# RWKV rows written with channels on partitions, and the diagonal carried in the scores

## The edit

`attend` swaps its operands: values and state become stationary, 32 channels at a time, and scores and r become the moving side, with up to 128 steps. A row then comes out with its 384 channels on partitions, as 12 blocks of 32, and its transposes are gone. With 48 channels for a head and blocks of 32, the middle block of a head pair takes 16 channels of each head; the values and the state are laid out with zeros beside them so that both heads can be accumulated into it. The diagonal is written into the scores with one predicated copy, and no longer multiplied with the values. ScalarE copies one of a row's two PSUM banks out, and VectorE adds the other to it, where VectorE added twice. The transposes of the first two rows at the start are replaced by nothing, and of the eight filling matmuls around them three stay.

```diff
+XT = 32
+TAIL = D - XT
+VW = E2 + TAIL
...
 WORK = {0: [("last", 0, 0)], 1: [("turn_k", 0, 0)], 2: [("pair", 0, 1, 0)], 3: [("row_0", 0, 0)],
-        4: [("pair", 0, 1, 2)], 5: [("row_1", 0, 0)], 6: [("pair", 0, 1, 4)], 7: [("turn_x", 0, 0)],
+        4: [("pair", 0, 1, 2)], 5: [("row_1", 0, 0)], 6: [("pair", 0, 1, 4)], 7: [("split_x", 0, 0)],
         8: [("last", 0, 1)], 9: [("turn_k", 0, 1)], 10: [("pair", 1, 0, 0)], 11: [("row_0", 0, 1)],
-        12: [("pair", 1, 0, 2)], 13: [("row_1", 0, 1)], 14: [("turn_x", 0, 1)], 15: [("pair", 1, 0, 4)]}
-DIAGONAL = {1: [("values", 1, 1)], 7: [("keys", 2, 0), ("keys", 2, 1)], 8: [("bonus", 2, 0), ("bonus", 2, 1)],
-            9: [("sums", 2, 0)], 14: [("sums", 2, 1), ("values", 2, 0)]}
+        12: [("pair", 1, 0, 2)], 13: [("row_1", 0, 1)], 14: [("split_x", 0, 1)], 15: [("pair", 1, 0, 4)]}
+DIAGONAL = {6: [("values", 1, 1)], 7: [("keys", 2, 0)], 8: [("bonus", 2, 0)], 9: [("sums", 2, 0)], 10: [("keys", 2, 1)],
+            12: [("bonus", 2, 1)], 14: [("sums", 2, 1)], 15: [("values", 2, 0)]}
...
-        NR, NV, NA = GP * CH, GP * E2, GP * 2 * CH
+        NR, NV, NA = GP * CH, GP * VW + HALF, GP * 2 * CH
...
-        state = state_area[:, :, D:E2]
-
-
-        ynat = sb("ynat", [P, B, DM])
+        state = state_area[:, :, TAIL:TAIL + D]
+
+
+        ynat = sb("ynat", [P, 2, DM])
...
                 pe.wait_ge(masked[g], masked_after(k, g, ("level", NL - 1)))
+                pe.wait_ge(vd_ready[g], k + 1)
                 pe.wait_ge(v_in[g], k * 16 + 16)
                 if k < 2 and (k, b) not in ((0, 0), (0, 1)):
                     before = last_level_at(k, b)
                     pe.wait_ge(masked[before[1]], masked_after(before[0], before[1], ("level", before[2])))
 
-                def from_state(i, a, h):
-                    ps, j = slice(a * PAD, a * PAD + D), (b % 2) * HP + i
-                    whole = a == 1 and h == 0
-                    out = (y if a == 0 else y_low)[h * HALF:(h + 1) * HALF, i * E2 + (0 if whole else a * D):i * E2 + (a + 1) * D]
-                    mm(out, r_[g][ps, j * CH + h * HALF:j * CH + (h + 1) * HALF],
-                       state_area[ps, b * HP + i, 0 if whole else D:E2],
-                       start=i == 0, stop=i == HP - 1 and whole, skip_group_check=True)
-
-                def from_steps(i, a, s, h):
-                    j = (b % 2) * HP + i
-                    hs, n = slice(s * HALF, (s + 1) * HALF), a * GP + j
-                    scores = (near if s == h else cross)[g][hs, n * HALF:(n + 1) * HALF]
-                    last = mm((y if s == 0 else y_low)[h * HALF:(h + 1) * HALF, i * E2 + a * D:i * E2 + (a + 1) * D],
-                              scores, v_[g][hs, j * E2 + a * D:j * E2 + (a + 1) * D], start=k == 0 and i == a == 0,
-                              stop=i == HP - 1 and a == 1, skip_group_check=True)
-                    if i == HP - 1 and a == 1:
+                def x_tile(i, a, tail):
+                    return 3 * i + (1 if tail else 2 * a)
+
+                def out_of(bank, q, steps):
+                    return bank[q % 4 * XT:(q % 4 + 1) * XT, q // 4 * P:(q // 4 + 1) * P][:, steps]
+
+                def from_state(i, a, tail):
+                    ps, j, q = slice(a * PAD, a * PAD + D), (b % 2) * HP + i, x_tile(i, a, tail)
+                    first = (TAIL + XT if tail else TAIL) if a == 0 else (0 if tail else XT)
+                    mm(out_of(y if a == 0 else y_low, q, slice(0, CH)), state_area[ps, b * HP + i, first:first + XT],
+                       r_[g][ps, j * CH:(j + 1) * CH], start=q < 4, stop=False, skip_group_check=True)
+
+                def scores_of_half(a, j, s, whole):
+                    n = a * GP + j
+                    if s == 1 and not whole:
+                        return near[g][HALF:CH, n * HALF:(n + 1) * HALF]
+                    zeros = v_[g][HALF:CH, GP * VW:GP * VW + HALF]
+                    first = near[g][0:HALF, n * HALF:(n + 1) * HALF] if s == 0 else zeros
+                    step = NR if s == 0 else near[g].offset + n * HALF - v_[g].offset - GP * VW
+                    return bass.AP(first.tensor, first.offset, [first.ap[0], [step, 2], [1, HALF]])
+
+                def from_steps(i, a, s, tail):
+                    j, q = (b % 2) * HP + i, x_tile(i, a, tail)
+                    first = j * VW + ((XT if tail else 0) if a == 0 else (D if tail else D + XT))
+                    whole = s == 0 or a == 0 and not tail or k == 0 and not (a == 1 and tail)
+                    begins = q < 4 and (not (a == 1 and tail) if k == 0 else not tail and a != s)
+                    ends = q >= 8 and (not tail or a == 1)
+                    last = mm(out_of(y if s == 0 else y_low, q, slice(0 if whole else HALF, CH)),
+                              v_[g][s * HALF:(s + 1) * HALF, first:first + XT], scores_of_half(a, j, s, whole),
+                              start=begins, stop=ends, skip_group_check=True)
+                    if ends:
                         last.then_inc(y_filled, 1)
 
-                for i in range(HP + 1):
-                    if k > 0 and i < HP:
-                        from_state(i, 0, 0)
-                        from_state(i, 1, 1)
-                        from_state(i, 0, 1)
-                        from_state(i, 1, 0)
-                    if i:
-                        for a in range(2):
-                            from_steps(i - 1, a, 0, 0)
-                            from_steps(i - 1, a, 1, 1)
-                            from_steps(i - 1, a, 0, 1)
+                for i in range(HP):
+                    if k > 0:
+                        from_state(i, 0, False)
+                        from_state(i, 1, False)
+                        from_state(i, 0, True)
+                        from_state(i, 1, True)
+                    from_steps(i, 1, 0, False)
+                    from_steps(i, 0, 1, False)
+                    from_steps(i, 0, 0, True)
+                    from_steps(i, 0, 1, True)
+                    from_steps(i, 0, 0, False)
+                    from_steps(i, 1, 1, False)
+                    from_steps(i, 1, 0, True)
+                    from_steps(i, 1, 1, True)
...
-            def turn_x(k, b):
-
-                pe.wait_ge(y_copied, k * B + b + 1)
-                if k < 2 and (k, b) not in ((0, 0), (0, 1)):
-                    pe.wait_ge(state_ready, k * B + b + 1)
-                elif k >= 2:
-                    pe.wait_ge(state_ready, k * B + 2 * (b // 2) + 2)
-                for m in range(KT):
-                    last = nc.tensor.transpose(banks(k, b)[3][:, m * P:(m + 1) * P],
-                                               ynat[:, b, m * P:(m + 1) * P], ident[:, :])
-                last.then_inc(xt_filled, 1)
...
-            keep_busy(2)
-            turn_x(0, 0)
-            keep_busy(2)
-            turn_x(0, 1)
-            keep_busy(4)
+            keep_busy(3)
...
+            def second_y_of(k, b):
+
+                act.wait_ge(y_filled, 8 * (k * B + b + 1))
+                if k * B + b >= 2:
+                    act.wait_ge(xlo_ready, k * B + b - 1)
+                if k == 0 and b >= 2:
+                    act.wait_ge(w1_lo_ready, STAGE.index("y_1") + 1)
+                copy(ynat[:, b % 2, :], second_y_bank(k, b)[:, 0:DM]).then_inc(second_y_copied, 1)
+
             def x_hi_of(k, b):
-                act.wait_ge(xt_filled, k * B + b + 1)
+                act.wait_ge(y_copied, k * B + b + 1)
                 copy(x_hi[k % 2][:, :, b * CH:(b + 1) * CH],
-                     banks(k, b)[3][:, 0:DM].rearrange("p (m t) -> p m t", m=KT)).then_inc(xhi_ready, 1)
+                     ynat[:, b % 2, :].rearrange("p (m t) -> p m t", m=KT)).then_inc(xhi_ready, 1)
...
+                    if what in ("row_0", "row_1"):
+                        second_y_of(k, 2 * g + (what == "row_1"))
...
                 if what == "values":
                     dve.wait_ge(diagonal_ready[g], k + 1)
-                    dve.wait_ge(v_in[g], k * 16 + 16)
-                    dve.wait_ge(xt_filled, (k - 1) * B + 2 * g + 2)
-                    nc.vector.tensor_tensor(
-                        rows(ynat, g).rearrange("p b (h d) -> p (b h) d", d=D), v_[g].rearrange("p (n d) -> p n d", d=D),
-                        diagonal[:, g * 2 * H:(g + 1) * 2 * H, None].broadcast_to([P, 2 * H, D]),
-                        ALU.mult).then_inc(vd_ready[g], 1)
+                    dve.wait_ge(masked[g], masked_after(k, g, ("level", NL - 2) if k < 2 else stages(k, g)[0]))
+                    nc.vector.copy_predicated(
+                        near[g].rearrange("p (a j t) -> p a j t", a=2, j=GP),
+                        diagonal_mask.rearrange("p (a j t) -> p a j t", a=1, j=1).broadcast_to([P, 2, GP, HALF]),
+                        diagonal[:, g * 2 * H:(g + 1) * 2 * H].rearrange("p (j a t) -> p a j t", a=2, t=1)
+                        .broadcast_to([P, 2, GP, HALF])).then_inc(vd_ready[g], 1)
 
             def output(k, b):
 
```

(91 more changed lines are left out.)

40 lines of the change are left out of this document (16 added, 24 removed).

## What the kernel has to compute

```python
def _attn_ref(r, k, v, w, u) -> np.ndarray:      # 4 batches, 8 heads, 768 steps, head size 48, f32
    for t in range(S):
        kt, vt, rt, wt = (k[:, :, t], v[:, :, t], r[:, :, t], w[:, :, t])
        cur = np.einsum('bhd,bhe->bhde', u[None] * kt, vt)
        y[:, :, t] = np.einsum('bhd,bhde->bhe', rt, state + cur)
        state = wt[:, :, :, None] * state + np.einsum('bhd,bhe->bhde', kt, vt)
...
def reference(**kwargs):
...
    x = np.ascontiguousarray(attn_out.transpose(0, 2, 1, 3)).reshape(B * S, H * D)   # 3072 x 384
    x = _moe_ref(x=x, **moe_kwargs)         # g(x @ w_in) @ w_out, 384 -> 2048 -> 384
    return _moe2_ref(x=x, **moe2_kwargs)    # ELU(x @ w_in) @ w_out, 384 -> 2048 -> 384
```

## Where the time went without the edit

| | |
|---|---|
| time, median of 3 runs | 983.83 us (981.79 to 985.12) |
| profiled execution | 985.15 us, span 983.3 us |
| granted TensorE clock | 1.0 |
| TensorE matmul busy | 970.6 us (99%), 10618 instructions |
| VectorE busy | 589.3 us (60%) |
| ScalarE busy | 502.8 us (51%) |
| chain that ended last | PE 94%, DVE 4%, issue 1%, DMA 1% |

### Profiler output for the unedited kernel

How to read it: one execution, slowest core, us unless ns; L and a number is a source line. 1 busy time by engine, 2 the same in 40 slices (tenths; PEclk the granted TensorE clock), 3 DMA queues, 4 the chain that set the end, 5 groups by cost and what they waited for, 6 DMA issues and landing times.

```text
span 983.3 us, 24153 instructions
## 1 busy us (share of the span) xinstructions
PE 970.6 (99%) x10618; PEld 795.8 (81%) x10618; DVE 589.3 (60%) x919; ACT 502.8 (51%) x896; POOL 48.7 (5%) x44
## 2 busy tenths in 40 slices
PE   7999999999999999999999999999999999999998
PEld 5899997878788888888888888888888888888886
DVE  6888878898988788887434645334334334333332
ACT  3665555454554535454556766445454544544444
POOL 6930000000000000000000000000000000000000
PEclk9999999999999999999999999999999999999999
DMA  8732312202220221112050100000000000000000
GB/s 300 261 118 89 115 60 105 72 29 81 99 82 3 98 87 77 70 46 98 1 194 33 33 33 0 33 33 2 31 33 33 33 1 33 33 1 0 33 1 33
DMA packets 24840, 61.79 MB, mean 63 GB/s; under 512 B 2464, under 2 KB 7200, under 8 KB 24736
## 3 DMA queue, kind: packets, MB, share of 16 engines
q1 hardware_dynamic: 24736, 60.25, 17.5%
HBM read 50.80 MB, written 9.44 MB: 61 GB/s over the span
## 4 chain that ended last, share of the span: by engine, by line
PE 94%; DVE 4%; issue 1%; DMA 1%; ACT 0%; SPq 0%; ACTq 0%; DVEq 0%
PE down_banks L713 41%; PE work_banks L713 29%; PE first_up_bank L713 21%; DVE att L1286 1%; PE work_banks L832 1%; PE work_banks L912 1%; DMA att<-wT_dram 1%; DVE g_lo L1452 0%; DVE scratch L1476 0%; DVE att L1298 0%; DVE work_banks L1298 0%; DVE att L1268 0%; DVE ynat L1414 0%; DVE ynat L1411 0%; DVE att L1259 0%
## 5 line engine op out<-in xcount | busy, mean ns | idle before, releaser
L713 PE MATMUL down_banks<-g_hi,wout_lo 128*128 128x512 f32 (+1 forms) x624 | 244.1, 391 | 0.2 <-DVE g_lo L1452 0.2
L713 PE MATMUL down_banks<-g_hi,wout_hi 128*128 128x512 f32 (+1 forms) x624 | 235.4, 377 | 0.4 <-issue 0.4
L713 PE MATMUL down_banks<-g_lo,wout_hi 128*128 128x512 f32 (+1 forms) x624 | 235.3, 377 | 0.0
L1452 DVE TENSOR_TENSOR g_lo<-scratch,g_hi 128x512 fp32r<-128x512 f32 (+1 forms) x192 | 128.2, 668 | 109.8 <-ACT g_hi L1035 109.6
L1035 ACT CAST g_hi<-scratch 128x512 fp32r<-128x512 f32 (+1 forms) x192 | 116.1, 605 | 96.4 <-PE down_banks L713 72.1
L1135 ACT ACTIVATE scratch<-first_up_bank,consts 128x512 f32<-128x512 f32 (+1 forms) x88 | 57.2, 650 | 191.8 <-PE first_up_bank L713 109.0
L713 PEld LDWEIGHTS down_banks<-g_hi,wout_lo 128*128 128x128 f32 x624 | 117.3, 188 | 25.4 <-DVE g_lo L1452 0.3
L713 PEld LDWEIGHTS down_banks<-g_hi,wout_hi 128*128 128x128 f32 x624 | 117.3, 188 | 24.2 <-issue 0.8
L713 PEld LDWEIGHTS down_banks<-g_lo,wout_hi 128*128 128x128 f32 x624 | 117.6, 188 | 21.2
L1551 DVE SCALAR_TENSOR_TENSOR scratch<-scratch,work_banks 128x512 f32<-128x512 f32 x72 | 49.6, 688 | 133.4 <-ACT scratch L1207 133.4
L713 PE MATMUL first_up_bank<-x_hi,win_lo 128*128 128x512 f32 (+1 forms) x336 | 127.9, 381 | 1.5 <-DVE g_lo L1452 0.9
(11 more groups left out here) (128 smaller groups left out, 1140.3 us busy)
## 6 DMA issues: line engine op xcount, KB each, us to landing
att<-rT_dram SPq DMA_DIRECT2D x12, 512.0 KB, 4.6
att<-kT_dram SPq DMA_DIRECT2D x12, 512.0 KB, 3.8
att<-wT_dram SPq DMA_DIRECT2D x12, 512.0 KB, 5.6
r_nat<-rN_dram SPq DMA_DIRECT2D x12, 384.0 KB, 4.5
k_nat<-kN_dram SPq DMA_DIRECT2D x12, 384.0 KB, 5.1
att<-vN_dram SPq DMA_DIRECT2D x12, 384.0 KB, 5.8
x_dram<-r_nat SPq DMA_DIRECT2D x18, 256.0 KB, 2.4
ynat<-x_dram SPq DMA_DIRECT2D x6, 768.0 KB, 4.2
```

Source lines behind the costliest of these rows:

```text
L713: return nc.tensor.matmul(out, lhsT, rhs, start=start, stop=stop, **kw)
L1452: nc.vector.tensor_tensor(g_of(g_lo, F), sum_of(F), g_of(g_hi, F).bitcast(F32), ALU.subtract).then_inc(glo_ready, 1)
```

## On the chip

| | before | after |
|---|---|---|
| time, median | 984.17 us (6 runs, 981.79 to 986.88) | 992.71 us (6 runs, 992.03 to 994.34) |
| profiled execution, span | 983.3 us | 992.5 us |
| TensorE matmul busy, instructions | 970.6 us, 10618 | 972.5 us, 10925 |
| TensorE idle (span less busy) | 12.7 us | 20.0 us |

The account below looks back on a forecast made before the run. The prediction took TensorE to bound the kernel, with VectorE and ScalarE having slack. Transposes gave -9 us, rows +3 us and the start roughly zero: -6 us, so 978 us, range 966 to 998.

Parts of the forecast that it names:

- what a row costs: Attention rows of later tiles: 1.65 us estimated with 48 matmuls, where 1.53 us was measured with 40.
- That term: Added row time: 0.12 us for 20 rows, about 1 us for the first tile's four rows, 3 us in all.
- The strongest way to slower: Rows: 64x32 parts overlap no better or wait on the same part; 2.6 us a row, 999 us; slower overall 0.30.
- the 23 ns: Spacing of 64x64, 96-column instructions in rows: may already be the columns, four parts together passing 4.2 columns a ns.
- The other two terms: Transposes taken out of TensorE's line, 9 us off; the start, roughly even.
- The transposes: TensorE: 72 removed, 10.7 us busy; twelve pairs at 0.69 us make 8.3 us, with switching 9 us off.
- switching: TensorE at each of the twelve transpose pairs: about 0.1 us more saved for each.
- the start even: At the start a copy joins the chain where a transpose leaves it, so it roughly evens out.
- VectorE has slack: In the slots VectorE and ScalarE have slack, so what the change moves between them should stay hidden.
- TensorE bounds the kernel: Where the change acts, TensorE is 94% of the chain that ended last; attention's matmul time adds directly to the end.
- the instructions of a row are issued fast enough: Rows of later tiles: by issue alone 96 instructions at 10.2 ns take 0.98 us, below the estimated 1.65 us.

## Looking back

### Why the prediction was wrong

The prediction was 978 us, 6 us faster; the kernel became 8.9 us slower. Its 992.7 us lie in the range given, 966 to 998, but the direction was wrong.

**Main cause: what a row costs, because of the order of its matmuls.** A row, the matmuls of one batch for scores with values and r with the state, went from 40 matmuls with a 64-column stationary side to 48 with a 32-column one, and the prediction sized it at 1.65 us against 1.53 before. It took 2.02 us. That term was to be 2.4 us over 20 rows, and it was some 9.7 us. The array works in eight parts here, two halves of its rows by four strips of 32 columns, and the prediction let them work as if each always had something to do. But a part is held by an instruction with 128 moving columns for 0.11 to 0.13 us, and the order of the change asks for one strip three times in twelve matmuls on each half of the rows; the matmuls behind wait for it. With the same matmuls dealt out to the parts in turn, and nothing else changed, a row took 1.51 us and the kernel 985.1 us, a ratio to the kernel before of 1.0016 where the changed kernel has 1.009: 7.3 of the 8.9 us lost. With the columns cut to two thirds and the order left alone a row took 1.34 us, two thirds of 2.02, so its time is columns held in line, and not instructions.

The strongest way to slower that the prediction named was this one, each matmul waiting for the one before on the same part, sized too high (2.6 us a row; the 999 us it gave lay 1 us outside the prediction's own range). The prediction left open what sets the 23 ns of an instruction with 64x64 stationary and 96 columns, and gave slower a chance of 0.30. The number of uses of each part could have been counted from the diff.

The row is not the whole miss. Even with 1.51 us for a row, less than the 1.65 of the prediction, the kernel was no faster than the one before. The other two terms failed too.

**The transposes: 9 us off was too much.** TensorE spent 10.7 us on them, and the prediction took all twelve pairs at their full length with 0.1 us of switching for each. No run shows such switching: in tiles 2 to 5 of the first MLP layer five pairs of eight gave back 0.62 to 0.67 us each. The pair at the start was counted too, though the sum then called the start even. The other three pairs gave back nothing: where they stood TensorE now waits, 0.56 us by the profile, for the low part of g, the activation of the MLP, from VectorE. With transposes put back there the slot took as long as without them. The step that failed is that VectorE has slack. Its 60% is a mean over the execution; these are the busy times in the kernel before, VectorE's the third behind the length, in the first tile and in tiles 2 to 5:

```profile
40.00:150.00 110.00, 108.75 (x2481) 101.88 (x2479) 93.75 (x164) 61.68 (x156) 18.75 (x15) 1.00 0.32 105
150.00:506.00 356.00, 355.01 (x5359) 286.10 (x5360) 286.57 (x469) 174.11 (x300) 0.00 (x0) 1.00 0.20 71
```

VectorE was busy for 93.75 of 110 us (85%) and for 286.6 of 356 us (80%). With VectorE making the low part of g ahead of its update of k, an input of the scores, those idle stretches went, but TensorE waited 4.1 us for the update of k instead, and the kernel took 995.1 us.

**The start does not even out.** The start is the time up to the first matmul of the MLP, and in the profiled executions it is 2.5 us longer. The prediction set one copy against one transpose and passed over the predicated copy that writes the diagonal into the scores, which now has to end before the first rows. It took 2.84 us there. Without it the first MLP matmul starts 1.9 us sooner, the first tile takes 119.2 us and not 122.0, and the kernel takes 989.2 us, 2.6 us less by the ratios, with intervals that overlap. But in the kernel that makes the low part of g sooner, with the same program at the start, the copy took 1.31 us, and the first MLP matmul started only 0.2 us later than without it: most of the 1.9 us came with the long copy, when a GpSimd operation had begun 0.15 us ahead of it. The idle time of TensorE before these rows was followed by half the granted clock for 3.4 us; with that stretch filled with matmuls the clock fell after the next idle stretch, and no gain is seen (995.0 us, ratio 1.0106, 1.0054 to 1.0158).

Right was that TensorE bounds the kernel (88% of the chain after) and that the instructions of a row are issued fast enough not to count.

How the start, the order and the waits add up in one execution is only known to some 2 us: the start was 32.4, 34.1 and 34.9 us in three kernels that differ only later, with a copy of 1.31, 2.84 and 2.83 us in it.

### What to carry to other kernels

When small matmuls are packed into parts of the array, count for each part how many moving columns fall on it and how soon it comes again, and write the matmuls so that the parts take turns: 48 matmuls in 2.02 or in 1.51 us differed in nothing else. Before work is taken off the busiest engine, look in those very slots at what the next instruction also waits for; a helper that is busy for 80 to 85% there can be without slack, whatever its mean says. Take a new operation's time from where it will stand, above all at the start.

### What the runs showed of the hardware

Eight f32 instructions with 64x32 stationary and 128 moving columns start within 50 ns on the eight parts of the array, and the same parts start again 0.13 us after the first. Eight parts then pass 7.1 columns a ns over a whole row, where instructions with 64x64 stationary and 96 columns passed 4.2 before.

The predicated copy of 128x1024 took 1.32 us in tiles 2 to 5, where GpSimd did nothing, but 2.84 us at the start of the changed kernel and 1.48 us at the start of the kernel whose idle time before the first rows was filled. VectorE's copy and GpSimd's product (start us, length us) in the changed kernel:

```profile
24.19 2.84 DVE L1409 COPY_PREDICATED att<-masks,diagonal 128x1024 f32<-128x1024 int32 x1
24.04 1.84 POOL L666 TENSOR_TENSOR r_nat<-r_nat,k_nat 128x768 f32<-128x768 f32 x1
```

and in the filled one:

```profile
24.41 1.48 DVE L1409 COPY_PREDICATED att<-masks,diagonal 128x1024 f32<-128x1024 int32 x1
24.68 2.90 POOL L666 TENSOR_TENSOR r_nat<-r_nat,k_nat 128x768 f32<-128x768 f32 x1
```

In the first GpSimd's product began 0.15 us ahead of the copy and kept its 1.84 us, and the copy took 1.5 us longer. In the second the copy began ahead of the product, and the product took 1.1 us longer. With the transposes put back the product began at 24.20 us and took 1.81, the copy began at 25.13 and took 2.05: it ended 1.17 us after the product, and in the changed kernel 1.15 us after it. With the copy left out the product took 1.82 us. The Trainium skill, "SBUF — State Buffer", in the section on its two separate sides, calls the port pair of VectorE and GpSimd an exclusive lock: of a VectorE operation with two inputs in SBUF and a GpSimd operation that reads SBUF, the one that starts first has it for its whole instruction. These traces agree: the one that began later ended late, and each without the other took 1.32 and 1.82 us. Where the two records start within 10 ns of each other, in the kernel with the low part of g made sooner, it was the product that took longer, 2.97 us.
